# Mixing output made in one step of 512 and 64 columns, with new orders on the engines, in a fused attention and MLP kernel

**Profiler page.** How to read it: one execution, slowest core, us unless ns; L and a number is a source line. 1 busy time by engine, 2 the same in 40 slices (tenths; PEclk the granted TensorE clock), 3 DMA queues, 4 the chain that set the end, 5 groups by cost and what they waited for, 6 DMA issues and landing times.

```text
span 726.5 us, 12383 instructions
## 1 busy us (share of the span) xinstructions
PE 717.5 (99%) x5035; PEld 632.7 (87%) x5038; DVE 296.6 (41%) x534; ACT 232.9 (32%) x531; POOL 174.9 (24%) x246
## 2 busy tenths in 40 slices
PE   8899999999999999999999999999999999999998
PEld 4788888988888888888888888888888888888887
DVE  6899984211221122111221122111393756649291
ACT  4677763111201121011210120101282735537270
POOL 7889879960000000000000004343100000000000
PEclk9999999999999999999999999999999999999999
DMA  9866524540000000000000001210001000010101
GB/s 352 282 211 232 214 84 112 137 115 1 1 0 1 1 0 1 1 1 0 1 1 0 1 1 48 68 45 15 0 1 43 10 27 27 1 52 2 53 0 53
DMA packets 17191, 39.87 MB, mean 55 GB/s; under 512 B 2032, under 2 KB 4592, under 8 KB 17136
## 3 DMA queue, kind: packets, MB, share of 16 engines
q1 hardware_dynamic: 17136, 39.09, 16.4%
HBM read 34.35 MB, written 4.72 MB: 54 GB/s over the span
## 4 chain that ended last, share of the span: by engine, by line
PE 98%; DVE 1%; issue 1%; ACT 0%
PE ps L496 28%; PE ps L498 28%; PE ps L497 28%; PE ps L605 3%; PE ps L561 2%; PE ps L512 1%; PE ps L525 1%; PE ps L591 1%; PE ps L665 1%; PE ps L535 1%; PE ps L627 1%; PE ps L572 1%; PE ps L544 1%; PE ps L506 1%; PE ps L577 1%
## 5 line engine op out<-in xcount | busy, mean ns | idle before, releaser
L1034 DVE SCALAR_TENSOR_TENSOR h_lo<-ps,h_hi 128x462 fp32r<-128x462 f32 (+1 forms) x80 | 51.1, 639 | 314.7 <-ACT h_hi L844 314.7
L844 ACT ACTIVATE h_hi<-ps 128x462 fp32r<-128x462 f32 (+1 forms) x80 | 44.5, 557 | 336.8 <-PE ps L498 336.8
L496 PE MATMUL ps<-x_hi,wa_a 128*128 128x462 f32 (+1 forms) x320 | 119.6, 374 | 0.0
L497 PE MATMUL ps<-x_lo,wa_a 128*128 128x462 f32 (+1 forms) x320 | 119.4, 373 | 0.0
L498 PE MATMUL ps<-h_hi,wb 128*128 128x462 f32 (+1 forms) x320 | 119.2, 373 | 0.0
L498 PE MATMUL ps<-x_hi,wa_a 128*128 128x462 f32 (+1 forms) x320 | 119.2, 372 | 0.0
L496 PE MATMUL ps<-h_hi,wb 128*128 128x462 f32 (+1 forms) x320 | 119.1, 372 | 0.0
L497 PE MATMUL ps<-h_lo,wb 128*128 128x462 f32 (+1 forms) x320 | 118.6, 371 | 0.0
L439 POOL CAST wa_a<-stage 128x512 fp32r<-128x512 f32 x16 | 9.8, 614 | 296.1 <-PE ps L498 296.1
L496 PEld LDWEIGHTS ps<-x_hi,wa_a 128*128 128x128 f32 x320 | 60.4, 189 | 7.1
L497 PEld LDWEIGHTS ps<-x_lo,wa_a 128*128 128x128 f32 x320 | 60.5, 189 | 6.8
(11 more groups left out here) (104 smaller groups left out, 1040.1 us busy)
## 6 DMA issues: line engine op xcount, KB each, us to landing
stage<-w_slots SPq DMA_DIRECT2D x48, 256.0 KB, 2.7
qk<-qk_t SPq DMA_DIRECT2D x16, 586.0 KB, 4.7
vg<-v_grp SPq DMA_DIRECT2D x16, 384.0 KB, 5.7
vw<-v_win SPq DMA_DIRECT2D x16, 320.0 KB, 3.0
out_t<-ostage SPq DMA_DIRECT2D x12, 231.0 KB, 2.0
out_t<-ostage SPq DMA_DIRECT2D x4, 230.5 KB, 2.0
out_t<-ostage SPq DMA_DIRECT2D x4, 230.0 KB, 2.1
um<-u_mix SPq DMA_DIRECT2D x1, 320.0 KB, 8.3
```

The source lines that it names most:

```text
L496: t.matmul(dst, w_lo, a_hi, start=start, stop=False)
L497: t.matmul(dst, w_hi, a_lo, start=False, stop=False)
L844: a.activation(h_hi[:, m % 4, 0:TILES[tile]], h_ps(m, TILES[tile]), ACT.Relu).then_inc(hhi_ready, 1)
L1034: v.scalar_tensor_tensor(h_lo[:, m % 4, 0:w], h_ps(m, w), 0.0, h_hi[:, m % 4, 0:w].bitcast(F32), ALU.max, ALU.subtract).then_inc(hlo_ready, 1)
```

**Old kernel.**

| what | before |
|---|---|
| median of 3 runs | 728.59 us (728.02 to 728.83) |
| the profiled execution's own time | 728.35 us |
| its span | 726.5 us |
| PE busy | 717.5 us (99%) |
| DVE busy | 296.6 us (41%) |
| ACT busy | 232.9 us (32%) |
| POOL busy | 174.9 us (24%) |
| granted PE clock | 1.0 of full speed |

**Reference program.**

```python
# attention: q, k, v are (4, 8, 576, 64)
q_d = q.reshape(B, H, Sd, 4, D).mean(axis=3)      # the same for k_d, v_d
out_up = np.repeat(sm_attn(q_d, k_d, v_d), 4, axis=2)
out_local = softmax(where(|i - j| < 4, scale * q @ k.T, -1e9)) @ v
x = (out_up + out_local) as (4, 576, 512)
# mixing over tokens, rank 32, and the MLP
xt = x.transpose(0, 2, 1)
h = xt @ U @ V
u = x + h.transpose(0, 2, 1)
x = u + np.maximum(u @ w_ch1, 0.0) @ w_ch2        # 512 -> 2048 -> 512
# gated MLP
h = np.maximum(x @ w_in, 0.0)                     # 512 -> 1024
conv_out = conv of 3 taps over tokens of h
return (h * sigmoid(conv_out) @ w_out)
```

**Patch.**

`mix_up` of a pair makes all 576 columns at once, 512 into bank 4 and 64 into a free part of bank 6, at the place of the former first half. On PE the pooled scores of rounds 5 to 15 come right behind it, ahead of the pooled transposes. On ACT the copy of the pooled transposes comes behind the local exponentials in rounds 4 to 15. On DVE the subtraction of the local maxima comes right behind the maxima; both additions of the mixing come together; the local sums are followed by `pool_qk`, then the guarded sums and the reciprocals, then `store_pair`. The local output now also waits for the mixing of three pairs before.

```diff
-        def u_ps(n, s):
-            return ps[:, 6 if (n, s) in ((NP - 3, 1), (NP - 2, 0), (NP - 1, 0)) else 4, 0:TN]
+        U_COLS = ((0, 512), (512, SEQ))
+        def u_ps(s):
+            return ps[:, 4, :] if s == 0 else ps[:, 6, D_AT + GH:D_AT + GH + SEQ - 512]
...
                 if n >= 2:
                     pe.wait_ge(zlo_ready, n - 1)          # local_output
+                if n >= 3:
+                    pe.wait_ge(u_stored, 2 * (n - 3) + 2)
...
                 pe.wait_ge(pdt_ready, min(n + 2, NP))     # tokens
-                if n == NP - 1:
-                    pe.wait_ge(u_stored, 2 * (n - 2) + 1)
-                elif n >= 2:
+                if n >= 2:
                     pe.wait_ge(u_stored, 2 * (n - 2) + 2)
...
-            def mix_up(n, s):
+            def mix_up(n):
                 pe.wait_ge(zlo_ready, n + 1)
-                pe.wait_ge(vm_made, 2)
+                if n == 0:
+                    pe.wait_ge(vm_made, 2)
                 if n < NP - 3:
-                    if s == 0:
-                        pe.wait_ge(plt_ready, n + 4)
-                    else:
-                        pe.wait_ge(u_stored, 2 * n + 1)
...
+                    pe.wait_ge(plt_ready, n + 4)
+                elif n < NP - 1:
+                    pe.wait_ge(xq_ready, n + 2)
                 else:
-                    pe.wait_ge(u_stored, 2 * (NP - 2) + s + 1)
-                t.matmul(u_ps(n, s), z4[:, n % 2, :], vm4[:, s * TN:(s + 1) * TN], start=True,
-                         stop=True).then_inc(u_ready, 1)
+                    pe.wait_ge(u_stored, 2 * n)
+                for s in range(2):
+                    t.matmul(u_ps(s), z4[:, n % 2, :], vm4[:, U_COLS[s][0]:U_COLS[s][1]], start=True,
+                             stop=True).then_inc(u_ready, 1)
...
                 if n >= 5:                                # PE, the rounds
-                    mix_up(n - 5, 0)
+                    mix_up(n - 5)
+                if 5 <= n < NP:
+                    pooled_scores(n)
                 if n >= 2:
                     pooled_transposes(n - 2)
-                if n < NP and n != 2:
+                if n < 5 and n != 2:
                     pooled_scores(n)
...
-                if n >= 5:
-                    mix_up(n - 5, 1)
...
-                if 2 <= n < NP + 2:                       # ACT
-                    copy_pooled(n - 2)
+                if not 4 <= n < NP:
+                    if n >= 2:
+                        copy_pooled(n - 2)
...
                 if 4 <= n < NP:
                     local_exponentials(n)
+                    copy_pooled(n - 2)
...
                 if n < NP:                                # DVE
                     local_maxima(n)
+                    less_maxima(n)
                 if n == NP:
                     last_reciprocals()
                 if n >= 5:
-                    add_mix(n - 5, 0)
-                if n == 4:
-                    less_maxima(n)
+                    add_mix(n - 5)
                 if n >= 4:
                     residual_z(n - 4)
-                if n < NP and n != 4:
-                    less_maxima(n)
...
                 if n < NP:
                     pooled_maxima(n)
-                if n >= 5:
-                    add_mix(n - 5, 1)
-                if n < NP:
-                    guarded_sums(n)
+                    local_sums(n)
                 if n >= NP:
                     residual_h(0, n - NP)
-                if n < 5:
+                if n + 1 < NP and n + 1 not in EARLY:
+                    pool_qk(n + 1)
+                if n < NP:
+                    guards(n)
                     reciprocals(n)
-                    if n + 1 not in EARLY:
-                        pool_qk(n + 1)
-                if 3 <= n < NP + 2:
+                if n >= 3:
                     store_pair(n - 2)
-                if 5 <= n < NP:
-                    reciprocals(n)
-                    if n + 1 < NP:
-                        pool_qk(n + 1)
```

More of the change, by code:

```diff
@@ L607, in mix_down @@
                 last.then_inc(z_added, 1)
-            def mix_up(n, s):
+            def mix_up(n):
                 pe.wait_ge(zlo_ready, n + 1)
-                pe.wait_ge(vm_made, 2)
+                if n == 0:
+                    pe.wait_ge(vm_made, 2)
                 if n < NP - 3:
-                    if s == 0:
-                        pe.wait_ge(plt_ready, n + 4)
-                    else:
-                        pe.wait_ge(u_stored, 2 * n + 1)
[L617 to L624, removed]
-                else:
-                    pe.wait_ge(u_stored, 2 * (NP - 2) + s + 1)
-                t.matmul(u_ps(n, s), z4[:, n % 2, :], vm4[:, s * TN:(s + 1) * TN], start=True,
-                         stop=True).then_inc(u_ready, 1)
+                    pe.wait_ge(plt_ready, n + 4)
+                elif n < NP - 1:
+                    pe.wait_ge(xq_ready, n + 2)
+                else:
+                    pe.wait_ge(u_stored, 2 * n)
+                for s in range(2):
+                    t.matmul(u_ps(s), z4[:, n % 2, :], vm4[:, U_COLS[s][0]:U_COLS[s][1]], start=True,
+                             stop=True).then_inc(u_ready, 1)
             def hidden(tile, m, ks=range(KC)):
@@ L706, in _ @@
             mix_down(NP - 2)
-            mix_up(NP - 3, 0)
-            mix_up(NP - 3, 1)
+            mix_up(NP - 3)
             hidden(0, 3, (0, 1))
             tokens(NP - 1)
-            mix_up(NP - 2, 0)
             hidden(0, 3, (2, 3))
-            mix_up(NP - 2, 1)
+            mix_up(NP - 2)
             mix_down(NP - 1)
             hidden(0, 4, (0, 1))
-            mix_up(NP - 1, 0)
-            mix_up(NP - 1, 1)
+            mix_up(NP - 1)
             hidden(0, 4, (2, 3))
@@ L969, in pooled_maxima, with local_sums @@
                 v.tensor_reduce(nmaxd, sd, AX_X, ALU.max).then_inc(dmax_ready, 1)
-            def guarded_sums(n):
+            def local_sums(n):
                 dve.wait_ge(lexp_ready, n + 1)
@@ L975, in guarded_sums, with guards @@
                                 ALU.add).then_inc(lsum_ready, 1)
+            def guards(n):
                 dve.wait_ge(lsum_ready, n + 1)
@@ L1015, in residual_z, with add_mix @@
                                 ALU.subtract).then_inc(zlo_ready, 1)
[L1017 to L1021, removed]
+            def add_mix(n):
+                at = n // PAIRS * XB
+                for s, (first, end) in enumerate(U_COLS):
+                    dve.wait_ge(u_ready, 2 * n + s + 1)
+                    tok = xt[:, n % PAIRS, at + first:at + end]
+                    v.tensor_tensor(tok, u_ps(s), tok, ALU.add).then_inc(u_stored, 1)
             def residual_x(tile, rounds, chunks=range(KC)):
@@ L1062, in _ @@
                     pooled_maxima(n)
-                if n >= 5:
-                    add_mix(n - 5, 1)
-                if n < NP:
-                    guarded_sums(n)
+                    local_sums(n)
                 if n >= NP:
                     residual_h(0, n - NP)
-                if n < 5:
+                if n + 1 < NP and n + 1 not in EARLY:
+                    pool_qk(n + 1)
+                if n < NP:
+                    guards(n)
                     reciprocals(n)
-                    if n + 1 not in EARLY:
-                        pool_qk(n + 1)
-                if 3 <= n < NP + 2:
+                if n >= 3:
                     store_pair(n - 2)
-                if 5 <= n < NP:
-                    reciprocals(n)
-                    if n + 1 < NP:
-                        pool_qk(n + 1)
             residual_h(0, 2)
             residual_z(NP - 2)
-            add_mix(NP - 3, 0)
-            add_mix(NP - 3, 1)
-            add_mix(NP - 2, 0)
+            add_mix(NP - 3)
             residual_h(0, 3)
-            add_mix(NP - 2, 1)
+            add_mix(NP - 2)
             residual_z(NP - 1)
-            add_mix(NP - 1, 0)
-            add_mix(NP - 1, 1)
+            add_mix(NP - 1)
             for tile in range(NT):
```

**Estimate beforehand.** TensorE and DVE together bound rounds of 6.57 us, to become about 6.50 with DVE setting them; eleven at 0.07 us give 0.8 us, ends and first rounds maybe 0.4: 727.4 us, 8 in 10 between 725.8 and 729.2.

**After the run.** Slower: a run takes 0.69% more time than it did.

The changed kernel takes 733.41 us (median of 6 runs, 732.73 to 733.71) against 728.13 us for the kernel before, run beside it (6 runs, 727.95 to 728.83): a ratio of 1.0069 with a 95% interval of 1.0056 to 1.0082. It is slower by about 5 us; 727.4 us was forecast.

What follows compares the result with a forecast made beforehand.

Steps and rivals of the forecast that it cites:

- TensorE's saving: On TensorE, both mixing parts made together need about 0.28 us instead of 0.14 and 0.33: 0.19 us less a round.
- the saving would turn into a wait: With DVE setting rounds of about 6.50 us, TensorE's 0.19 us a round becomes waiting for the store of a pair.
- the other dependencies still seem to fit: In the rounds, TensorE slides later against DVE behind the moved store, and no other wait was expected; no size given.
- DVE's gain of 0.03 to 0.1 us a round: On DVE, same operations and columns in a new order; gaps at waits of 0.03 to 0.1 us a round may close.
- The gain after the last pair: Merged mixing outputs after the last pair, with earlier pooling in the first rounds, may add 0.4 us of gain.
- The other side: Ring from store through mixing, pooled scores and pooling to store exceeds DVE's work: 6.8 us rounds, about 731 us; slower 0.15.

**Why the prediction was wrong.**

The main cause is DVE's new order. It puts the store of a pair behind the pooling of queries and keys, and with that it closes a ring: a chain over TensorE and DVE in which each operation waits for the one ahead of it, and which leads back to its own start one round later. This ring takes 6.92 us, where a round was 6.57 us. The new order also puts both additions of the mixing ahead of the residual of z (what is left of the mixed-down values when they are rounded) and of what follows it, which holds the round at 6.88 us even when the store is early.

In the runs that take the order back, the merged mixing output and TensorE's new order stay. With DVE's old order back (the store ahead of the pooling, the subtraction of the maxima behind the residual), only 64 of the 576 columns added ahead of the residual, and ACT's copy of the pooled transposes put back to fit, the kernel took 729.51 us against 728.41 us before (ratio 1.0013), while the change as made has 1.0069. With the store left late and only the 64 columns ahead of the residual the ratio was 1.0053; with DVE's and ACT's old order and both additions ahead of the residual it was 1.0064. Of the 4.88 us lost at the start of the MLP's second layer, 3.58 lie in rounds 5 to 15 and 1.61 behind them; the rounds ahead gained 0.31.

- **TensorE's saving was right.** The forecast gave the merged mixing output 0.28 us in place of 0.14 + 0.33. It measured 0.28 us. That the saving would turn into a wait was right too.
- **The step that failed: "the other dependencies still seem to fit".** The forecast let DVE set the round at about 6.50 us and took the later store for a wait that costs TensorE only its slack. But a down-mixing that waits for the store gives its mixing output later, and the next additions on DVE wait for that: from the store's end to the additions 1.76 us, and from the additions through pooling and store 5.16 us, which is 6.92 us. With the late store alone put into the kernel before, ten rounds took 76.56 us instead of 66.20 and the kernel 738.29 us against 727.97. In the change the subtraction of the maxima fills most of the gap on DVE, so the late store costs less there than alone.
- **A second path was missed: both additions ahead of the residual of z.** The local output on TensorE waits for the residual. With 512 + 64 columns added first, it comes 0.81 us after the mixing output (69.69 to 70.50) plus its own 0.30 us; before, only one half of some 0.45 us stood ahead of it. TensorE waited 3.3 us for it from 30 to 105 us, and 0.4 us in each of rounds 16 and 17, which have no scores and no pooling and where DVE had been idle for 1.96 us and more. In rounds 5 to 15 that wait only took the place of a wait for the store: with the 64 columns alone ahead of the residual and the store left late, TensorE waited 0.43 us a round for the store, ten rounds took 70.25 us (69.78 in the change), and only the stretch behind them got shorter, from 31.70 to 30.38 us. With the store early, the two additions do cost the rounds: ten took 69.17 us with both ahead of the residual and 67.36 with the 64 columns alone. The chain then ran over DVE and ACT, 6.88 us: the additions delay the subtraction, the subtraction ACT's exponentials, and those, in ACT's order, the copy that the next store waits for.
- **DVE's gain of 0.03 to 0.1 us a round had the wrong sign.** From start to start, the operations of a DVE round add up to 6.92 us. In it the additions start 0.53 us after the second part of the subtraction, where before the next operation followed it after 0.33 us; these 0.20 us are the wait for the mixing output. The other 6.72 us are 0.15 us more than the 6.57 of before. The maxima with the subtraction right behind them take 0.85 us to the next start instead of 0.76, and the pooled maxima, which now stand right behind the residual of z, 0.79 instead of 0.67. No run took this part alone; it follows from the two timelines.
- **The gain after the last pair was a loss.** The forecast added 0.4 us of gain from there and from the first rounds. The first rounds gave 0.31 us; the end of the pairs lost 1.61 us, of which 1.32 us came back with the residual of z ahead of the 512 columns.
- **The other side was named, and its price was low.** The ring from the store back to the store was given as the strongest way to a slower kernel, with rounds of 6.8 us and 731 us. Its path was put over the pooled scores and pooled maxima, while the chain runs over the additions, and the measured rounds are 6.92 us. The range ended at 729.2 us and left it out.

What stays open: how the last 0.13% split up between the later 512 columns in that run (0.3 us of wait a round on TensorE) and the rest of the change, and what the 0.15 us of DVE's own time would cost without the late store.

**What to carry to other kernels.**

Where two engines are both full, a move in one engine's program is priced by rings, not by its own work: follow each result that is moved later to the engine that waits for it, and on to where that engine's next result is needed by the first, and add up the rows until the path closes. Do this for every operation that now stands behind something else, here for the store and for what stands behind both additions, since two paths of nearly equal length (6.92 and 6.88 us) hide each other: opening one only shows the other. An order on one engine (ACT's copy behind its exponentials) can depend on an order on another (DVE's early subtraction), so undo them together.

**What the runs showed of the hardware.**

TensorE's clock fell in one of the kernels, in every second round. With DVE's store and subtraction in their old places but ACT's copy still late, TensorE waited about 1.0 us for that copy and 0.3 us for the residual of z in a round. Windows of that kernel, one round each (us, then the busy time and count of PE, PE's weight loads, DVE, ACT and POOL, then the granted clock and DMA):

```profile
49.40:58.80 9.40, 8.07 (x135) 6.61 (x134) 7.96 (x16) 4.60 (x16) 7.45 (x10) 0.82 0.66 217
58.80:66.60 7.80, 6.47 (x135) 5.40 (x134) 5.43 (x13) 4.58 (x15) 4.30 (x6) 1.00 0.44 149
```

The rounds alternate between 7.80 us at full clock, 2.4 GHz, and 9.40 us at a mean of 0.82, so part of the round at 1.2 GHz. There the transposes took 1.16 us (57.83) instead of 0.74 (66.07). With only the 64 columns added ahead of the residual besides, that wait was 0.8 us a round, there was none for the residual, and the clock stayed at a mean of 1.0. So the waits, which look like 1.3 us a round, cost 1.6 us more in every second round. The Trainium skill, "TensorE: Matmul & The Clock Gate", Part 1, says that the array's clock has two levels and that activity releases the lower one; these rows agree with it.

Neighbouring operations of DVE overlap in some cases and not in others. After the change the pooling starts 0.08 us before the sums ahead of it end (65.47 against 64.73 + 0.82), but the subtraction starts 0.04 us after the maxima that it needs (68.68 against 67.83 + 0.81). The Trainium skill, "VectorE: DVE Perf Modes", "The DRAIN you can't avoid", says of a chain of copies that a semaphore after each costs nothing extra. These rows do not speak against it: the sums and the maxima both signal a semaphore, so the 0.12 us between the two cases are not the price of a signal.

Needing the result ahead is not the only such case. The residual of z works on partitions 64 to 127 alone, and after the change the pooled maxima right behind it start 0.04 us after its end (70.86 against 70.53 + 0.29), although they need nothing of it. Even the operation behind the pooled maxima is late then. Two of the kernels run the addition of the 512 columns right behind the pooled maxima. With the store late and the residual directly ahead of the maxima, the addition starts 0.03 us after the maxima end (63.86 against 63.07 + 0.76). With the store early and the subtraction between the residual and the maxima, it starts 0.08 us before they end (63.83 against 63.16 + 0.75). No run shows why; that the residual uses other partitions is a guess.
